# Clipping in place of Relu in one activation, short copies handed to ScalarE, and low parts of g subtracted on GpSimd

## Chip, cores and metric

The kernel runs on one core of one Trainium2 chip. The metric is device time in microseconds, the median over runs.

## The reference

Sliding-window attention with sink tokens, then two feed-forward nets on its output, all in float32:

```python
keep = (pos_k < 4) | ((rel >= 0) & (rel < 128))        # 2 batches, 8 heads, 768 tokens, head size 64
a = softmax(where(keep, q @ k.T / 8, -1e9));  x = a @ v  # x: 1536 tokens x 512
h = x @ w_in                                            # 512 x 2048
g = where(h >= 1, h, where(h <= -1, 0, (h + 1)**2 / 4));  y = g @ w_out
out = (sigmoid(y @ w_gate) * (y @ w_val)) @ w_out2      # hidden size 1536
```

## The kernel before

Every large product is made of three float32r products: each operand is held as a high part (its value rounded to float32r) and a low part (value minus high part), and high x high, low x high and high x low are added in PSUM (`product`, L612 to L614). High parts are made by a cast, low parts by a subtraction. Weights come from HBM through a staging buffer of 3 slots; ScalarE casts the high part (L990), GpSimd subtracts the low part (L1097).

The 1536 tokens are worked on in three tiles t of 512. The attention of a tile is 32 units (a head and a block of 128 queries), grouped in jobs (a head and its 2 to 4 blocks); a pair is the two heads of 128 columns of x. The attention of t = 0 runs alone. The attention of t = 1 runs beside the first net on t = 0, that of t = 2 beside the first net on t = 1; then come the first net on t = 2 and the whole second net, with no attention.

The class `Order` writes one list of steps for all engines, each with its queue in order. The list is paced by TensorE: a net's chunk f (128 hidden columns) has four up steps (one for each k-block) and four down steps; each of them is a place. `up` and `down` call `tick`, which moves the place on and puts in whatever is due: every third place a weight cut, and the attention's stages at (unit's begin + lag). Units begin every 3.5 places beside the net, and the lags stand in the tables ALONE and BESIDE. The down steps of chunk f come behind the up steps of chunk f + 2. In `activate` a chunk's elementwise work is placed: bend at once, combine 2, high_g 3 and low_g 4 places later.

What these stages do, by engine (first net):

- ScalarE: high_q (cast of queries, L911), exp (L940), copy of the transposed probabilities (L949), high_x (L977), weight casts (L990), bend: half = Relu(0.5 h + 0.5) out of the bank (L999), high_g (L1008).
- VectorE: neg (scores + bias, with the maximum, L800), high_k (cast of keys, L759), copy for units with sinks (L809, output probT), gather of sink columns (L819), norm: row sum + 1e-9 (L840), reciprocal (L843), product into x_tokens (L849), low_x (L856), combine: min(half, 1) x half (L869), then max with the bank into g_full (L876), and low_g (L881).
- GpSimd: low_q (L1059), low_k (L1067), overlay of sink and window columns (L1088), low parts of weights (L1097); before the list, two masks and memsets (L1033, L1035, L1073, L1074).
- TensorE: scores (L635, L636), turn (transposes, L650), weigh (L668), turn_sinks (L680), turn_x (L704).

In GpSimd's `low_q` the engine waits for all of its own earlier subtractions. half and g_full have 2 buffers, the parts of g 3.

Of the kernel before, what the change touches and what calls it, by code (L numbers as in the profile page):

```python
# [13 lines left out]
P = 128  # L14
TILE = 512
SINKS = 4
# [133 lines left out]
class Order:  # L150
# [125 lines left out]
    def attention(self, t, pace, **lag):  # L276
# [9 lines left out]
        for m, u in enumerate(units):  # L286
# [33 lines left out]
            if last and j == geo.jobs_of(t, kc)[-1]:  # L320
                place(at, "norm", pair)
# [45 lines left out]
    def activate(self, net, t, f):  # L367
        g = len(self.g_no)
        self.g_no[(net, t, f)] = g
        self.have("combine", g - 2)  # L370
        self.put("bend", g, net, t, f)
# [10 lines left out]
        for places, action in ((2, combine), (3, lambda: self.put("high_g", g)), (4, lambda: self.put("low_g", g))):  # L382
# [27 lines left out]
    def lay_out(self):  # L410
# [6 lines left out]
        early.append((.5, 1, lambda: self.add("later_masks")))  # L417
        for n, at in enumerate(FIRST_STAGES):
# [58 lines left out]
def build(nc, qT, kT, v, both_limits, w_in, w_mid, w_gate, w_val, w_out, out, x_general):  # L477
# [10 lines left out]
    with ctx:  # L488
# [68 lines left out]
        for name in ("s_ready", "s_filler", "s_const", "s_zeroed", "s_small", "s_flag", "s_mask", "s_warm", "d_limits",  # L557
# [3 lines left out]
                     "d_w2", "s_weight_high_scalar", "s_weight_high_vector", "s_weight_low", "s_up", "s_down", "s_half", "s_square", "s_full",  # L561
# [171 lines left out]
        def _(e):  # L733
# [44 lines left out]
            for step in order.steps:  # L778
# [7 lines left out]
                elif kind == "high_k":  # L786
# [25 lines left out]
                elif kind == "gather":  # L812
# [23 lines left out]
                elif kind == "norm":  # L836
                    pair, = at
                    i, u = pair % 2, geo.last_unit(geo.jobs_of(*divmod(pair, KC))[-1])
                    own.wait_ge("s_exp", u + 1)
                    vec.tensor_scalar(rinv[:, i, :, :], rsum[:, i, :, :], 1e-9, None,  # L840
                                      ALU.add).then_inc(sem["s_inverse"], 1)
# [16 lines left out]
                elif kind == "cut" and order.cut_by[at[0]][0] == "vector":  # L858
# [3 lines left out]
                                    wstage[:, n % STAGES, :]).then_inc(sem["s_weight_high_vector"], 1)  # L862
                elif kind == "combine":
# [4 lines left out]
                    if net == 0:  # L868
# [522 lines left out]
```

## Time and profile before

| | us |
|---|---|
| median of 3 runs | 699.6 (695.36 to 700.37) |
| the profiled execution | 699.86 |
| its span, first to last instruction | 698.1 |
| TensorE busy | 671.2 |
| VectorE, ScalarE, GpSimd busy | 304.8, 290.2, 289.3 |

A profile shows one execution. PE is TensorE, PEld its weight loads, DVE VectorE, ACT ScalarE, POOL GpSimd, SP the engine that issues most transfers. L12 is line 12 of the kernel. PEclk is the granted TensorE clock as a share of full speed. "Idle before" is an engine's time without work just ahead of an instruction, and behind the arrow stands what ended it.

### The profile page before, as it was taken

What the parts mean: (1) busy time and instruction counts of PE and PEld (TensorE: products, weight loads), DVE (VectorE), ACT (ScalarE), POOL (GpSimd) and SP (SyncE); (2) the same over time, 40 slices, a digit from 0 to 9 for tenths busy, and PEclk for the clock granted to TensorE, in tenths of its full rate; (3) what the DMA queues carried; (4) which work ended last, traced back from release to release, by engine and by line L of the source; (5) the groups of instructions that cost most, each with busy time, mean ns of one, the idle gap of its engine ahead of it and who ended that gap; (6) DMA issues with size and microseconds to landing.
All of it is one profiled execution on the core that took longest, in us unless ns stands there. A gap on an engine that the chain in (4) does not pass through costs nothing.

```text
span 698.1 us, 9063 instructions
## 1 busy us (share of the span) xinstructions
PE 671.2 (96%) x3219; PEld 546.7 (78%) x3219; DVE 304.8 (44%) x618; ACT 290.2 (42%) x647; POOL 289.3 (41%) x266
## 2 busy tenths in 40 slices
PE   6997999998899998999999999999999999999998
PEld 4876878777687886878888888888888888888886
DVE  6757566674676667557455341111121111211111
ACT  4865455655544565445455451112321122321122
POOL 5676556673644776346687640002220002300021
PEclk9999999999999999999999999999999999999999
DMA  4563233444322221224454430002130002310011
GB/s 135 174 168 109 70 97 103 118 131 113 89 78 62 88 76 52 71 76 121 120 162 138 135 111 0 1 1 60 46 120 1 1 0 63 123 42 1 0 31 60
DMA packets 66846, 54.89 MB, mean 79 GB/s; under 512 B 4656, under 2 KB 54192, under 8 KB 66800
## 3 DMA queue, kind: packets, MB, share of 16 engines
q1 hardware_dynamic: 66112, 53.91, 26.9%
q8 instruction: 26, 0.43, 0.2%
q10 hardware_dynamic: 688, 0.39, 0.2%
q14 instruction: 20, 0.16, 0.1%
HBM read 54.81 MB, written 3.15 MB: 83 GB/s over the span
## 4 chain that ended last, share of the span: by engine, by line
PE 80%; DVE 9%; ACT 3%; DMA 3%; POOL 2%; issue 2%; DVEq 0%; ACTq 0%
PE bank L612 23%; PE bank L614 23%; PE bank L613 23%; PE bank L668 4%; DVE half_activated L869 2%; PE bank L635 2%; PE bank L650 2%; POOL weight_low_early L1097 1%; PE bank L636 1%; DVE g_full L876 1%; DMA weight_stage<-in_w_in 1%; POOL weight_low_late L1097 1%; PE bank L704 1%; DMA weight_stage<-in_w_gate 1%; DVE g_low L881 1%
## 5 line engine op out<-in xcount | busy, mean ns | idle before, releaser
L1097 POOL TENSOR_TENSOR weight_low_early<-weight_stage,weight_high_early 128x512 fp32r<-128x512 f32 x122 | 165.5, 1364 | 298.4 <-ACT weight_high_early L990 295.6
L876 DVE TENSOR_TENSOR g_full<-bank,half_activated 128x512 f32<-128x512 f32 x84 | 58.1, 691 | 206.3 <-PE bank L614 189.4
L612 PE MATMUL bank<-x_high,weight_high_early 128*128 128x512 f32 x324 | 131.9, 407 | 0.1
L614 PE MATMUL bank<-x_high,weight_low_early 128*128 128x512 f32 x324 | 128.2, 396 | 0.0
L613 PE MATMUL bank<-x_low,weight_high_early 128*128 128x512 f32 x324 | 127.9, 395 | 0.0
L1008 ACT CAST g_high<-g_full 128x512 fp32r<-128x512 f32 x84 | 52.1, 620 | 136.6 <-DVE g_full L876 135.3
L881 DVE TENSOR_TENSOR g_low<-g_full,g_high 128x512 fp32r<-128x512 f32 x84 | 69.4, 826 | 42.9 <-ACT g_high L1008 42.7
L990 ACT CAST weight_high_early<-weight_stage 128x512 fp32r<-128x512 f32 x117 | 70.4, 616 | 42.3 <-PE bank L614 19.0
L612 PE MATMUL bank<-g_high,weight_high_early 128*128 128x512 f32 x192 | 78.6, 409 | 0.0
L614 PE MATMUL bank<-g_high,weight_low_early 128*128 128x512 f32 x192 | 75.2, 391 | 0.0
L613 PE MATMUL bank<-g_low,weight_high_early 128*128 128x512 f32 x192 | 75.2, 391 | 0.0
L614 PEld LDWEIGHTS bank<-x_high,weight_low_early 128*128 128x128 f32 x324 | 61.7, 190 | 13.6
L612 PEld LDWEIGHTS bank<-x_high,weight_high_early 128*128 128x128 f32 x324 | 62.0, 191 | 11.1 <-POOL weight_low_early L1097 0.9
L613 PEld LDWEIGHTS bank<-x_low,weight_high_early 128*128 128x128 f32 x324 | 61.9, 191 | 10.3
L940 ACT ACTIVATE prob<-neg_scores,neg_max 128x260 f32<-128x260 f32 (+1 forms) x96 | 47.4, 494 | 43.1 <-DVE neg_max L800 42.6
L869 DVE SCALAR_TENSOR_TENSOR half_activated<-half_activated 128x512 f32<-128x512 f32 x48 | 46.3, 965 | 37.2 <-ACT half_activated L999 36.9
L1002 ACT ACTIVATE half_activated<-bank 128x512 f32<-128x512 f32 x36 | 21.5, 598 | 98.6 <-PE bank L614 98.6
L613 PE MATMUL bank<-x_low,weight_high_late 128*128 128x512 f32 x156 | 61.7, 395 | 0.0
L614 PE MATMUL bank<-x_high,weight_low_late 128*128 128x512 f32 x156 | 61.6, 395 | 0.0
L612 PE MATMUL bank<-x_high,weight_high_late 128*128 128x512 f32 x156 | 61.6, 395 | 0.0
L668 PEld LDWEIGHTS bank<-values,probT 128*128 128x128 f32 x352 | 51.9, 193 | 10.4 <-issue 3.0
L668 PE MATMUL bank<-values,probT 128*128 128x64 f32 x352 | 51.9, 267 | 1.3 <-ACT probT L949 0.8
(102 smaller groups left out, 1041.8 us busy)
## 6 DMA issues: line engine op xcount, KB each, us to landing
weight_stage<-in_w_mid SPq DMA_DIRECT2D x42, 256.0 KB, 2.8
weight_stage<-in_w_in SPq DMA_DIRECT2D x40, 256.0 KB, 2.8
weight_stage<-in_w_out SPq DMA_DIRECT2D x22, 256.0 KB, 2.7
weight_stage<-in_w_gate SPq DMA_DIRECT2D x18, 256.0 KB, 2.8
weight_stage<-in_w_val SPq DMA_DIRECT2D x18, 256.0 KB, 2.9
out<-out_stage SPq DMA_DIRECT2D x12, 256.0 KB, 2.1
k_raw<-in_kT SPq DMA_DIRECT2D x16, 165.0 KB, 3.1
q_raw<-in_qT SPq DMA_DIRECT2D x15, 128.0 KB, 3.2
```

Of the source, the lines that this page charges most:

```text
L612: ten.matmul(dst, lhs[0], rhs[0], start=first, stop=False)
L613: ten.matmul(dst, lhs[0], rhs[1], start=False, stop=False)
L614: return ten.matmul(dst, lhs[1], rhs[0], start=False, stop=last)
L668: done = ten.matmul(o[:, place * P + h * HD:place * P + (h + 1) * HD], probT[:, u % PTN, c * P:(c + 1) * P], values[:, pair % VALUES, base ...
L869: vec.scalar_tensor_tensor(out=half[:, i, :], in0=half[:, i, :], scalar=1.0, in1=half[:, i, :], op0=ALU.min, op1=ALU.mult).then_inc(sem["s ...
L876: vec.tensor_tensor(gfull[:, i, :], bk[:, :], half[:, i, :], ALU.max if net == 0 else ALU.mult).then_inc(sem["s_full"], 1)
L881: vec.tensor_tensor(gl[:, g % GDEPTH, :], gfull[:, g % 2, :], gh[:, g % GDEPTH, :].bitcast(F32), ALU.subtract).then_inc(sem["s_g_low"], 1)
L940: sca.activation(prob[:, i, n, cols], negS[:, u % 4, cols], ACT.Exp, bias=nmax[:, i, n:n + 1], scale=-1.0, accum_out=rsum[:, pair % 2, pla ...
L990: sca.copy(slot_high[slot], wstage[:, n % STAGES, :]).then_inc(sem["s_weight_high_scalar"], 1)
L1002: sca.activation(half[:, i, :], bk[:, :], ACT.Sigmoid).then_inc(sem["s_half"], 1)
L1008: sca.copy(gh[:, g % GDEPTH, :], gfull[:, g % 2, :]).then_inc(sem["s_g_high"], 1)
L1097: gps.tensor_tensor(slot_low[slot], wstage[:, n % STAGES, :], slot_high[slot].bitcast(F32), ALU.subtract).then_inc(sem["s_weight_low"], 1)
```

## The change

- bend (first net): VectorE clips the bank to [-1, 1] into half (new step limit, put just ahead of bend), and ScalarE squares 0.5 x half + 0.5 in place; max with the bank is as before.
- low_g of chunks 0 to 31 (the first net on t = 0 and 1) goes from VectorE to GpSimd. GpSimd's low_q waits for those too.
- high_k and gather of the jobs with t = 1 and 2, and the sum + 1e-9 (new step sum), go from VectorE to ScalarE.
- The memsets of the cut sinks' tiles and the table of shares are made at 13 and 15 of the attention alone instead of before the list.
- Lags in ALONE and BESIDE change, and the places of combine, high_g and low_g: 1.8, 3 and 5.4 for the first net on t = 0 and 1, else 0, 3.6 and 6.

```diff
-ALONE = dict(scores=0, neg=.5, exp=1, high_q=.1, high_k=.1, low_q=.6, low_k=.6, load=1, gather=1.9, turn_sinks=3.2, copy_sinks=3.5, weigh_sinks=4.3, turn=2.1, copy=2.5,
-             weigh=4, norm=4.6, turn_x=6.3, high_x=6.6, low_x=7.1, values=4.1, sinks=1.5)
-BESIDE = dict(scores=0, neg=0.3, exp=1.2, high_q=1.1, high_k=-1.5, low_q=0.95, low_k=1.75, load=5.2, gather=4.2, turn_sinks=5.8, copy_sinks=7.5,
-              weigh_sinks=8, turn=5, copy=5.1, weigh=8.3, norm=8.6, turn_x=10.5, high_x=10.8, low_x=10.7, values=10.6, sinks=9.9, cut_sinks=-3,
-              low_sinks=6.3, overlay=1)
+ALONE = dict(sum=3.6, scores=0, neg=0.5, exp=1, high_q=0.1, high_k=0.2, low_q=0.6, low_k=0.6, load=1.4, gather=1.9, turn_sinks=2.2, copy_sinks=3.5,
+             weigh_sinks=4.3, turn=2.1, copy=2.4, weigh=3.7, norm=4.6, turn_x=5.8, high_x=6, low_x=7.1, values=4.1, sinks=1.5)
+BESIDE = dict(sum=2, scores=0, neg=0.3, exp=1.2, high_q=0.5, high_k=-1.5, low_q=-1.85, low_k=1.55, load=6.2, gather=5.2, turn_sinks=5.8,
+              copy_sinks=7.5, weigh_sinks=8, turn=5, copy=5.1, weigh=8.1, norm=7.6, turn_x=10.5, high_x=9.8, low_x=10.7, values=10.6, sinks=9.9,
+              cut_sinks=-3.2, low_sinks=5.7, overlay=-0.8)
+LOW_GS = 32
+LATER_ZEROS, LATER_SHARES = 13, 15
+PLACES_0 = dict(combine=1.8, high_g=3, low_g=5.4)
+PLACES_1 = dict(combine=0, high_g=3.6, low_g=6)
...
+        if net == 0:
+            self.put("limit", g, net, t, f)
         self.put("bend", g, net, t, f)
...
-        for places, action in ((2, combine), (3, lambda: self.put("high_g", g)), (4, lambda: self.put("low_g", g))):
+        at = PLACES_0 if net == 0 and t < 2 else PLACES_1
+        for places, action in ((at["combine"], combine), (at["high_g"], lambda: self.put("high_g", g)),
+                               (at["low_g"], lambda: self.put("low_g", g))):
...
+                elif kind == "limit":
+                    g, net, t, f = at
+                    bk = bank[order.bank[("up", net, t, f, "in")]]
+                    own.wait_ge("s_up", order.up_no[(net, t, f, "in")])
+                    if g >= 2:
+                        own.wait_ge("s_full", g - 1)
+                    vec.tensor_scalar(half[:, g % 2, :], bk[:, :], -1.0, 1.0, ALU.max, ALU.min).then_inc(sem["s_limited"], 1)
...
                     if net == 0:
-                        vec.scalar_tensor_tensor(out=half[:, i, :], in0=half[:, i, :], scalar=1.0, in1=half[:, i, :],
-                                                 op0=ALU.min, op1=ALU.mult).then_inc(sem["s_square"], 1)
-                        own.wait_ge("s_square", g + 1)
...
                     if net == 0:
-                        sca.activation(half[:, i, :], bk[:, :], ACT.Relu, bias=one_half[:, 0:1],
+                        own.wait_ge("s_limited", g + 1)
+                        sca.activation(half[:, i, :], half[:, i, :], ACT.Square, bias=one_half[:, 0:1],
                                        scale=0.5).then_inc(sem["s_half"], 1)
...
+                elif kind == "sum":
+                    pair, = at
+                    i, u = pair % 2, geo.last_unit(geo.jobs_of(*divmod(pair, KC))[-1])
+                    own.wait_ge("s_exp", u + 1)
+                    if pair >= 2:
+                        own.wait_ge("s_norm", pair - 1)
+                    sca.activation(rinv[:, i, :, :], rsum[:, i, :, :], ACT.Copy, bias=1e-9).then_inc(sem["s_inverse"], 1)
...
+                elif kind == "low_g" and at[0] < LOW_GS:
+                    g, = at
+                    own.wait_ge("s_g_high", g + 1)
+                    own.wait_ge("s_low_q", queries[0])
+                    if g >= GDEPTH:
+                        own.wait_ge("s_down", 4 * (g - GDEPTH + 1))
+                    lows_of_g[0] = g + 1
+                    gps.tensor_tensor(gl[:, g % GDEPTH, :], gfull[:, g % 2, :], gh[:, g % GDEPTH, :].bitcast(F32),
+                                      ALU.subtract).then_inc(sem["s_g_low"], 1)
```

## Rows read from the trace of the kernel before

**Rows 1.** The page, busy time: us, share of the span, instructions of each engine.

```profile
PE 671.2 (96%) x3219; PEld 546.7 (78%) x3219; DVE 304.8 (44%) x618; ACT 290.2 (42%) x647; POOL 289.3 (41%) x266
```

**Rows 2.** Busy time by stage: stretch, its length, busy us, PEclk, DMA share, GB/s.

```profile
0.00:48.70 48.70, 42.03 (x279) 33.94 (x279) 32.86 (x119) 35.16 (x118) 32.78 (x38) 0.96 0.56 156
48.70:189.00 140.30, 129.46 (x663) 103.76 (x662) 86.78 (x191) 76.85 (x192) 85.81 (x85) 0.98 0.39 108
189.00:305.00 116.00, 110.05 (x582) 90.44 (x582) 78.06 (x174) 60.72 (x139) 61.60 (x63) 0.99 0.24 69
305.00:421.00 116.00, 115.89 (x508) 95.10 (x507) 57.61 (x62) 59.05 (x101) 74.81 (x55) 1.00 0.44 125
```

**Rows 3.** Waits of PE, 48.7 to 305 us: in total, times, longest.

```profile
PE bank L635 <- DVE probT L809: 6.5, 5, 3.9
PE bank L704 <- DVE x_tokens L849: 4.0, 6, 1.2
PE bank L650 <- DVE neg_max L800: 3.0, 5, 1.6
PE bank L635 <- DVE prob_sinkT_cut L833: 1.7, 7, 0.2
```

**Rows 4.** Timeline of PE, three instructions with the idle time before them.

```profile
10.64 0.36 PE L635 MATMUL bank<-k_high,q_cut 128*128 128x260 f32 x1 [2.81 <-DVE q_cut L764]
64.51 0.36 PE L635 MATMUL bank<-k_high,q_cut 128*128 128x260 f32 x1 [3.86 <-DVE probT L809]
192.18 0.38 PE L650 MATMUL bank<-identity,prob 128*128 128x128 f32 x1 [1.63 <-DVE neg_max L800]
```

**Rows 5.** Busy time in four short stretches, columns as in rows 2.

```profile
66.00:68.00 2.00, 2.00 (x9) 1.81 (x8) 1.22 (x6) 1.87 (x5) 1.25 (x3) 0.50 0.20 57
68.00:70.00 2.00, 2.00 (x8) 1.62 (x8) 0.80 (x2) 0.69 (x1) 2.00 (x3) 0.65 0.82 238
...
192.00:194.00 2.00, 1.82 (x5) 1.55 (x6) 1.77 (x5) 1.76 (x5) 1.14 (x2) 0.57 0.03 7
194.00:196.00 2.00, 2.00 (x8) 1.65 (x7) 1.72 (x5) 0.00 (x0) 1.47 (x2) 0.58 0.60 184
```

**Rows 6.** Groups of DVE, 48.7 to 305 us: busy, mean ns | idle before.

```profile
L869 DVE SCALAR_TENSOR_TENSOR half_activated<-half_activated 128x512 f32<-128x512 f32 x32 | 29.0, 907 | 11.6 <-ACT half_activated L999 11.4
L881 DVE TENSOR_TENSOR g_low<-g_full,g_high 128x512 fp32r<-128x512 f32 x32 | 24.1, 752 | 6.3 <-ACT g_high L1008 6.0
L759 DVE CAST k_high<-k_raw 128x264 fp32r<-128x264 f32 (+2 forms) x23 | 16.0, 697 | 0.0
L819 DVE COPY prob_sink<-prob 128x8 f32<-128x8 f32 (+1 forms) x16 | 7.6, 476 | 0.1
L840 DVE TENSOR_SCALAR row_inverse<-row_sum 128x8 f32<-128x8 f32 x8 | 5.3, 664 | 0.7 <-ACT prob L940 0.7
```

**Rows 7.** Two lines of DVE, 48.7 to 305 us: ns at least/median/most.

```profile
L869 DVE SCALAR_TENSOR_TENSOR half_activated<-half_activated x32: 679/693/1820, 56.6 to 301.8; 128x512 f32<-128x512 f32 x32
...
L876 DVE TENSOR_TENSOR g_full<-bank,half_activated x32: 691/691/692, 57.5 to 302.6; 128x512 f32<-128x512 f32 x32
```

**Rows 8.** Groups of POOL, 48.7 to 305 us, columns as in rows 6.

```profile
L1097 POOL TENSOR_TENSOR weight_low_early<-weight_stage,weight_high_early 128x512 fp32r<-128x512 f32 x53 | 72.8, 1377 | 28.7 <-ACT weight_high_early L990 28.1
...
L1088 POOL TENSOR_TENSOR prob<-prob 128x128 f32<-128x128 f32 x48 | 25.2, 524 | 41.5 <-ACT prob L940 39.5
L1059 POOL TENSOR_TENSOR q_cut<-q_raw,q_cut 64x256 fp32r<-64x256 f32 (+1 forms) x23 | 22.8, 990 | 33.3 <-ACT q_cut L911 31.1 <-POOL weight_low_early L1097 2.1
```

**Rows 9.** Groups of the whole run, by shape, columns as in rows 6.

```profile
L1002 ACT ACT_TABLE_LOAD x1 | 1.3, 1283 | 0.0
...
L916 ACT CAST k_high<-k_raw 128x264 fp32r<-128x264 f32 x2 | 0.8, 412 | 1.3 <-DMA k_raw<-in_kT 1.3
```

**Rows 10.** Timeline at the start: begin, us, instruction.

```profile
6.78 2.84 DVE L773 TENSOR_SCALAR key_below_n_sink<-key_position,limits_float 128x128 f32<-128x128 f32 x1
...
7.73 1.80 POOL L1074 MEMSET values_sink_cut<- 96x2048 f32 x1
```

More of the change, by code:

```diff
@@ L320, in attention @@
             if last and j == geo.jobs_of(t, kc)[-1]:
+                place(at, "sum", pair)
                 place(at, "norm", pair)
@@ L417, in lay_out @@
         early.append((.5, 1, lambda: self.add("later_masks")))
+        early.append((LATER_ZEROS, 6, lambda: self.add("zero")))
+        early.append((LATER_SHARES, 6, lambda: self.add("shares")))
         for n, at in enumerate(FIRST_STAGES):
@@ L785, in _ @@
                     vec.tensor_copy(bias2[:, 1, 0:SINKS], kept[:, 0:SINKS]).then_inc(sem["s_mask"], 1)
-                elif kind == "high_k":
+                elif kind == "high_k" and geo.job(at[0])[2] == 0:
                     high_k(*at)
@@ L811, in _ @@
                                       ALU.mult).then_inc(sem["s_probT_laid"], 1)
-                elif kind == "gather":
+                elif kind == "gather" and geo.job(at[0])[2] == 0:
                     j, = at
@@ L877, in _ @@
                                       ALU.max if net == 0 else ALU.mult).then_inc(sem["s_full"], 1)
-                elif kind == "low_g":
+                elif kind == "low_g" and at[0] >= LOW_GS:
                     g, = at
                     own.wait_ge("s_g_high", g + 1)
+                    own.wait_ge("s_g_low", LOW_GS)
                     vec.tensor_tensor(gl[:, g % GDEPTH, :], gfull[:, g % 2, :], gh[:, g % GDEPTH, :].bitcast(F32),
@@ L926, in _ @@
                     high_q(*at)
+                elif kind == "high_k" and geo.job(at[0])[2] >= 1:
+                    later_k(*at)
+                elif kind == "gather" and geo.job(at[0])[2] >= 1:
+                    j, = at
+                    s, hb, t, b, qbs, k0 = geo.job(j)
+                    pair, h, sinks = geo.pair_of(j), hb % geo.per, geo.outside(qbs)
+                    own.wait_ge("s_exp", geo.last_unit(j) + 1)
+                    own.wait_ge("s_sinks_turned", pair - 1)
+                    own.wait_ge("s_gather", geo.with_sinks(j) - 1)
+                    sca.copy(psink[:, pair % 2, 0:len(sinks) * geo.per * SINKS].rearrange(
+                        "p (n h s) -> p n h s", h=geo.per, s=SINKS)[:, :, h, :],
+                             prob[:, j % 2, sinks[0]:len(qbs), SINK]).then_inc(sem["s_gather"], 1)
+                elif kind == "sum":
[5 more added lines that the diff above has]
+                    sca.activation(rinv[:, i, :, :], rsum[:, i, :, :], ACT.Copy, bias=1e-9).then_inc(sem["s_inverse"], 1)
                 elif kind == "exp":
@@ L1033, in _ @@
             gps.memset(vsink[:], 0.0).then_inc(sem["s_zeroed"], 1)
-            gps.memset(shares[:], 1.0).then_inc(sem["s_zeroed"], 1)
-            own.wait_ge("s_zeroed", 2)
-            gps.affine_select(out=shares[:, 0, :], in_=shares[:, 0, :], compare_op=ALU.is_gt, fill=0.0, base=0,
-                              pattern=[[-1, P]], channel_multiplier=1).then_inc(sem["s_shares"], 1)
-            gps.affine_select(out=shares[:, 1, :], in_=shares[:, 1, :], compare_op=ALU.is_ge, fill=0.0, base=0,
-                              pattern=[[1, P]], channel_multiplier=-1).then_inc(sem["s_shares"], 1)
-            lows, queries, overlays = [0], [0], [0]
+            lows, queries, overlays, zeroed, lows_of_g = [0], [0], [0], [1], [0]
             def low_q(j, n=0):
```

43 lines of the change are left out of this document (30 added, 13 removed).

## The prediction

> **What bounds the kernel now.** I read the page's busy shares first, then busy time by stage, then who TensorE waited for, then its clock, and last the groups of the three engines that serve it (DVE, ACT, POOL). TensorE (PE) is busy for 671.2 of 698.1 us and the other three for about 290 to 305 each [rows 1], so only the hidden parts of PE's own time and its gaps can be won. By stage [rows 2] the run falls in two halves. From 305 us on, where only the two feed-forward nets run, PE has 0.1 us of gaps in 116, and all that follows is of the same kind: no gap is left there to win. Ahead of it lie 48.7 us of attention alone (PE idle 6.7 us) and the two stretches in which the attention of the next 512 tokens runs beside the first net (48.7 to 189 and 189 to 305): idle 10.8 and 6.0 us, together 16.8. The whole case is about these 305 us.
>
> The waits of PE over those two stretches name VectorE (DVE) nearly alone: 6.5 us for probT, 4.0 for x_tokens, 3.0 for neg_max, 1.7 for the low part of the sinks [rows 3], 15.2 of the 16.8. Two gaps stand out in the timeline, 3.86 us ending at 64.51 and 1.63 us ending at 192.18 [rows 4]. Right behind each of them the granted clock falls to 0.50, the lower level, 1.2 GHz [rows 5]. From 66 us it reads 0.50 over 2 us and 0.65 over two more, so 2 + 2 x 0.35 / 0.5 = 3.4 us at half speed, 1.7 us lost; from 192 us it reads 0.57 and 0.58, 2 x (0.43 + 0.42) = 1.7 us lost again.
>
> Why is DVE late when it is busy for only 165 of these 256 us? Its queue is in order, and its long instructions between two SBUF tiles stretch: L869 takes 679 ns at best and 1820 at worst [rows 7], a mean of 907, and L881, L759, L819 and L840 (eight columns, 664 ns) are long for the same reason [rows 6]. L876, with an operand in PSUM, keeps to 691 or 692 ns [rows 7]. Of L869's 29.0 us, 32 x (907 - 679) ns = 7.3 us are stretch. GpSimd (POOL) holds them up: at the start L773 needs 2.84 us for 128 columns and ends at 9.62, just behind POOL's 1.80 us memset that ends at 9.53 [rows 10].
>
> **The change, part by part.** (1) *The bend.* L869 (29.0 us in the two stretches [rows 6]) goes. In its place DVE clips the bank to [-1, 1] (limit) and ACT squares that. The limit has no row; its nearest are L876, the same shape out of a bank, 691 to 692 ns, and from below L869's best, 679 ns [rows 7]. I take 691: 32 x 0.691 = 22.1 us, and as it reads PSUM it should stretch as little as L876 does. Square on ACT reads SBUF in place of a bank; I take it at no change to Relu. The number of hand-overs rises by one (DVE, ACT, DVE, ACT, then POOL), but a chunk's low part is due 5.4 places behind its up products, and its first down product comes 16 places behind them. A place (one of a chunk's four up steps or four down steps) is 116 / 128 = 0.9 us here, so ten of them are 9 us, and none of this chain's length is on the path.
>
> (2) *Low parts of g on POOL* (g below 32, just these two stretches). DVE loses L881, 24.1 us. POOL gains 32 instructions of L1097's shape: 1.377 us each [rows 8], 44.1 us; at L881's rate on DVE it would be 24.1. I take 44.1.
>
> (3) *Short copies to ACT* from the second attention pass on: k_high (L759, 16.0 us of DVE), gather (L819, 7.6) and the sum's first step (L840, 5.3). ACT's price is bounded by L916, 412 ns for 264 columns [rows 9], taken in proportion for 396 and 660 columns: 8 x 0.41 + 7 x 0.62 + 8 x 1.03 = 15.9 us, and at most 24 x 0.41 = 9.9 for the others: 25.8 at most, some 17 if most of an instruction is its fixed part. ACT goes from 137.6 us [rows 2] to at most 163 of 256, so the work finds room; what waits behind it in ACT's queue is exp, by half a microsecond at a time, against five places (about 4.5 us) between scores and turn.
>
> So DVE goes from 164.8 to 164.8 - 29.0 - 24.1 - 16.0 - 7.6 - 5.3 + 22.1 = 104.9 us, 41% of the stretch, and loses the instructions that stretched most. POOL goes from 147.4 to 191.5.
>
> (4) *Places.* norm is due a place earlier (7.6 for 8.6) with turn_x unmoved at 10.5: a good part of the 4.0 us for x_tokens should go. On POOL's queue overlay (1 to -0.8) and low_q (0.95 to -1.85) move ahead, so POOL now stands and waits for exp and for ACT's query copy, and the weight cuts, low_k and low_g queue behind. PE waits for those cuts; they lie some 17 places ahead of their use.
>
> (5) *Memsets.* Two memsets (0.3 and 1.8 us) leave the start. L773 can then end with POOL's k_low near 7.6 instead of 9.62, and with it the query cut for which PE waits 2.81 us [rows 4]: 2.0 us won. They come back in the attention alone, where one long memset can hold a DVE copy once; I charge 0.5 (bounds 0 and 1.8). Net 1.5.
>
> *The sum.* Of the DVE waits I take as gone: probT 6.5 less 0.7, neg_max 3.0 less 0.5, x_tokens 4.0 less 1.5, and 0.3 of small ones; the sinks' 1.7 stay, as that chain is bank to ACT to DVE and no part of it changes. That is 5.8 + 2.5 + 2.5 + 0.3 = 11.1. The two clock pieces behind the big gaps: 2 x 1.7 = 3.4. The start: 1.5. Together 16.0. From the profiled execution's 699.9 us (698.1 of span and 1.8 around it), which is 0.3 above the median of the runs shown, that gives 683.9, so 684. The lower bound: all 16.8 us of gaps, all that the clock costs in these 305 us (48.7 x 0.04 + 140.3 x 0.02 + 116 x 0.01 = 5.9 [rows 2]) and 2.0 at the start, 24.7 in all: 675.2, and a microsecond less for matmuls that stall with no gap on record: 674.
>
> *Two rules weighed.* The rows show that POOL and a DVE instruction between SBUF tiles hold each other up, at L773 and L869 [rows 7, 10]. The Trainium skill, SBUF — State Buffer, "SBUF: two separate sides", says the two share one port pair as an exclusive lock, taken by a GpSimd instruction or by a DVE one with two SBUF inputs or in a two-port mode; the trace agrees. By that rule the moved work is good twice, since L869 and L881 stop asking for the lock. Against the change speaks the Trainium skill, GPSIMD Engine Reference, "Engine selection": elementwise work with two inputs belongs on VectorE, as GpSimd is about twice as slow. The trace agrees here too, 1.377 against 0.752 us; what it would cost is the first rival below.
>
> **Rivals.** *POOL becomes the bound (slower).* POOL waited 109 us in the two stretches, 256.3 - 147.4 [rows 2]: 41.5 before the overlays, 33.3 before low_q, nearly all the rest before weight cuts [rows 8]. With 191.5 us of work there is room for 64.8 us of waiting in 256.3, and for 50.3 at the forecast's length. The earlier places of overlay and low_q are ones at which POOL stands still for ACT. Should those two waits stay as they are (74.8 us), the stretch becomes 191.5 + 74.8 = 266.3, 10.0 longer, and with the start's 1.5 back the time is 708.4. It decides from 64.8 us of waiting on. For it: the queue is in order. Against it: a POOL that is later waits less for ACT, as exp is then done, and waiting of a lightly loaded engine is mostly being early. Chance 0.10.
>
> *POOL eats most of the gain (about no change).* The waits shrink to 60 us: the stretch is 251.5, 4.8 shorter, with the start 6.3: 693.6. PE's waits would then be for low parts of weights, k_low or overlays in place of DVE. Chance 0.17.
>
> *ACT switches tables.* If Square weren't in the table that exp uses, each chunk would need two loads of 1.283 us [rows 9]: 64 x 1.283 = 82 us more on ACT, 163 + 82 = 245 us of 256, and in front of the exps: 715 or so. Against it: Relu and Copy shared exp's table all through this stretch. Chance 0.03.
>
> *The gaps only shift (little gain).* DVE's waits are partly chains of latency (PE, DVE, ACT, POOL, PE), and DVE now stands at limit until PE ends a chunk. If only the two big gaps go with their clock pieces: 5.5 + 3.4 + 1.5 = 10.4, 689.5, which is still inside the forecast's side. Counted in it.
>
> **How the numbers follow.** Forecast and its smaller form (674 to 692.5) 0.66; below 674, 0.04; around no change 0.17; slower by POOL 0.10, by tables 0.03. The range leaves out 0.04 below and about 0.14 above 698: 674 to 698. A measurement of this kernel tells about 1% (7 us) from no change, as the three runs lie within 5.0 us. Faster by over 1% is below 692.6: 0.70. Within 1%: 0.18. Slower than 706.6: 0.12.
>
> **What would show it.** Right: PE idle in the two stretches near 5 us instead of 16.8, hardly any wait for probT or neg_max, the clock at 1.00 behind 60 and 190 us, DVE near 105 us there, POOL near 190, L773 under 1 us, the stage from 305 us on as long as before. Wrong: PE waiting for weight_low, k_low, q_cut or overlaid prob; table loads beside the exps; DVE's limit longer than 0.7 us; or PE's gaps at the same instructions as before although DVE is free, which would mean latency and not DVE's load.

## The result, and the profile after

The changed kernel takes 693.74 us (median of 20 runs, 691.64 to 695.61) against 697.64 us (20 runs, 695.36 to 700.37) for the kernel before: ratio 0.9943 [0.9929, 0.9957], 3.9 us faster where 16 were forecast, and by the bound of the prediction no change that counts (within 1%). The profiled executions say 5.2 us: 694.65 with a span of 692.9 against 699.86 with 698.1. The execution of before from which the forecast was made lay 2.2 us above the median of the 20.

The page of the changed kernel, busy time: us, share of the span, instructions of each engine.

```profile
PE 669.2 (97%) x3218; PEld 544.8 (79%) x3219; DVE 237.9 (34%) x534; ACT 303.8 (44%) x699; POOL 316.3 (46%) x298
```

Against [rows 1] VectorE has lost 66.9 us of work, GpSimd and ScalarE have gained 27.0 and 13.6. By stage, the changed kernel, columns as in [rows 2]:

```profile
0.00:48.70 48.70, 43.34 (x286) 33.93 (x288) 31.73 (x115) 36.14 (x124) 34.26 (x38) 1.00 0.59 163
48.70:189.00 140.30, 129.11 (x664) 104.17 (x662) 55.78 (x148) 84.64 (x223) 98.70 (x101) 0.96 0.38 106
189.00:305.00 116.00, 113.02 (x600) 93.35 (x601) 54.97 (x140) 65.54 (x158) 77.91 (x79) 1.00 0.26 73
305.00:421.00 116.00, 115.19 (x504) 94.09 (x503) 47.12 (x63) 59.85 (x101) 70.76 (x53) 1.00 0.43 121
```

In the stretch from 48.7 to 305 us the work moved as forecast: DVE 55.78 + 54.97 = 110.8 us where 104.9 was forecast (164.8 before), POOL 176.6 where 191.5 was (147.4), ACT 150.2 where at most 163 was (137.6). But PE is idle for 11.2 + 3.0 = 14.2 us there, after 16.8 before [rows 2], where I had forecast about 5. From 189 to 305 the gaps did halve, 6.0 to 3.0. From 48.7 to 189 they did not: 10.8 to 11.2, and the clock there is lower than before, 0.96 for 0.98.

What PE waited for in those two stretches, in total, times, longest, the changed kernel:

```profile
PE bank L663 <- DVE neg_max L813: 7.0, 4, 5.6
PE bank L648 <- DVE prob_sinkT_cut L846: 1.8, 7, 0.4
PE bank L648 <- DVE probT L822: 0.9, 3, 0.5
PE bank L717 <- DVE x_tokens L859: 0.8, 1, 0.8
```

Against [rows 3]: probT fell from 6.5 to 0.9 and x_tokens from 4.0 to 0.8, both as forecast. neg_max rose from 3.0 to 7.0, and 5.6 of that is one gap. The timeline around it, all engines, begin and duration in us, with the idle time before an instruction in brackets (L1096 is low_q, L925 high_q, L1156 a weight's low part, L1123 the low part of g, L889 combine, L813 neg):

```profile
59.12 0.82 ACT L1012 CAST values_sink_cut<-values_sink 16x256 fp32r<-16x256 f32 x2
...
59.97 0.40 ACT L925 CAST q_cut<-q_raw 64x256 fp32r<-64x256 f32 x1
...
60.45 0.72 POOL L1096 TENSOR_TENSOR q_cut<-q_raw,q_cut 64x256 fp32r<-64x256 f32 x1 [1.52 <-ACT q_cut L925]
...
61.24 1.26 POOL L1156 TENSOR_TENSOR weight_low_early<-weight_stage,weight_high_early 128x512 fp32r<-128x512 f32 x1
...
62.46 1.26 POOL L1123 TENSOR_TENSOR g_low<-g_full,g_high 128x512 fp32r<-128x512 f32 x1
...
63.83 0.69 DVE L889 TENSOR_TENSOR g_full<-bank,half_activated 128x512 f32<-128x512 f32 x1 [5.81 <-POOL g_low L1123]
...
64.44 0.42 DVE L813 CUSTOM_DVE_ANT_0 neg_scores<-bank,bias_rest 128x260 f32<-128x260 f32 x1
...
65.01 0.45 PE L663 MATMUL bank<-identity,prob 128*128 128x128 f32 x1 [5.61 <-DVE neg_max L813]
```

Read it from the end. PE stands 5.61 us until neg_max is there. neg is a 0.42 us instruction that is queued behind combine, and combine stood 5.81 us for a low part of g: g_full has two buffers, so combine of a chunk must wait until the low part two chunks earlier has been taken out of its buffer. That low part now lies in GpSimd's queue behind low_q and a weight cut; low_q stood 1.52 us for ScalarE's cast of the queries, and that cast stood behind the two cuts of the sinks. TensorE is held up by GpSimd, and VectorE, which the view names, is only the messenger. Here, where the net starts, chunks follow each other with no down steps between them, so combine of chunk 2 comes early. The clock in and behind this gap, changed kernel, columns as in [rows 5]:

```profile
62.00:64.00 2.00, 0.00 (x0) 0.00 (x0) 0.17 (x1) 0.00 (x0) 1.73 (x2) 0.80 0.25 73
64.00:66.00 2.00, 0.99 (x3) 0.92 (x4) 1.71 (x5) 1.45 (x5) 0.24 (x1) 0.50 0.88 260
66.00:68.00 2.00, 2.00 (x6) 1.52 (x6) 0.69 (x1) 0.79 (x2) 2.00 (x3) 0.50 0.00 0
68.00:70.00 2.00, 2.00 (x9) 1.71 (x8) 1.04 (x3) 1.26 (x4) 1.75 (x3) 0.50 0.00 0
168.00:170.00 2.00, 1.16 (x7) 1.02 (x8) 0.69 (x1) 0.00 (x0) 0.45 (x1) 0.75 0.57 175
170.00:172.00 2.00, 2.00 (x8) 1.61 (x7) 0.87 (x2) 0.59 (x1) 0.00 (x0) 0.50 0.35 103
...
192.00:194.00 2.00, 2.00 (x13) 1.72 (x13) 0.58 (x2) 0.70 (x3) 1.87 (x2) 1.00 0.27 78
```

The clock falls while PE still stands, and the level of 1.2 GHz lasts until 70 us: 3.4 us lost, twice the 1.7 of before [rows 5]. At 192 us, where before had a piece, the clock is at 1.00, but a new piece stands at 169 to 172 us (1.7 us lost, with the 0.90 that follows up to 174). The kernel before had two more pieces that neither the prediction nor [rows 5] names:

```profile
12.00:14.00 2.00, 2.00 (x9) 1.55 (x7) 1.48 (x4) 1.83 (x7) 1.31 (x1) 0.50 0.77 203
...
50.00:52.00 2.00, 2.00 (x6) 1.60 (x5) 0.00 (x0) 0.62 (x1) 0.92 (x1) 0.50 0.77 212
```

Each cost 1.7 us, and both are gone in the changed kernel.

The groups behind the terms of the prediction, 48.7 to 305 us of the changed kernel, columns as in [rows 6]:

```profile
L879 DVE TENSOR_SCALAR half_activated<-bank 128x512 f32<-128x512 f32 x33 | 22.6, 689 | 14.9 <-PE bank L627 14.9
...
L889 DVE TENSOR_TENSOR g_full<-bank,half_activated 128x512 f32<-128x512 f32 x33 | 22.8, 690 | 22.3 <-ACT half_activated L1037 16.0 <-POOL g_low L1123 5.8
...
L1037 ACT ACTIVATE half_activated<-half_activated,one_half 128x512 f32<-128x512 f32 x33 | 23.9, 724 | 44.6 <-DVE half_activated L879 44.6
...
L937 ACT CAST k_high<-k_raw 128x264 fp32r<-128x264 f32 (+2 forms) x23 | 12.7, 552 | 0.0
...
L966 ACT ACTIVATE row_inverse<-row_sum 128x8 f32<-128x8 f32 x8 | 1.7, 208 | 0.0
...
L1156 POOL TENSOR_TENSOR weight_low_early<-weight_stage,weight_high_early 128x512 fp32r<-128x512 f32 x53 | 68.4, 1292 | 15.9 <-ACT weight_high_early L1030 15.3
L1123 POOL TENSOR_TENSOR g_low<-g_full,g_high 128x512 fp32r<-128x512 f32 x32 | 41.2, 1289 | 2.3 <-ACT g_high L1048 1.6
```

Every price is near the forecast: limit 689 ns (691), low part on GpSimd 1289 (1377), and GpSimd's own weight cuts fell from 1377 [rows 8] to 1292 ns with most of VectorE's instructions between SBUF tiles gone. What is not in the forecast stands behind the bars: combine's 16.0 us of waiting for ScalarE's Square, and its 5.8 for GpSimd.

The start went as forecast. The changed kernel's timeline, VectorE's key mask (L773 of before) and PE's first scores for queries:

```profile
6.40 0.28 DVE L786 TENSOR_SCALAR key_below_n_sink<-key_position,limits_float 128x128 f32<-128x128 f32 x1
...
8.31 0.36 PE L648 MATMUL bank<-k_high,q_cut 128*128 128x260 f32 x1 [0.82 <-DVE q_cut L777]
```

The mask takes 0.28 us for 2.84 [rows 10] and PE's wait is 0.82 for 2.81 [rows 4], ending at 8.31 for 10.64.

### The profile page after: what moved, and what is told of

It is laid out like the page before. It is cut to its first block, busy times and chain, and to the rows that moved or that the text cites. A ratio compares the mean times of both kernels' runs of the same rounds, so it can differ in the third digit from the quotient of the medians.

```text
span 692.9 us, 9220 instructions
## 1 busy us (share of the span) xinstructions
PE 669.2 (97%) x3218; PEld 544.8 (79%) x3219; DVE 237.9 (34%) x534; ACT 303.8 (44%) x699; POOL 316.3 (46%) x298
## 4 chain that ended last, share of the span: by engine, by line
PE 67%; POOL 3%; DMA 3%; ACT 2%; DVE 2%; issue 2%; DVEq 0%; POOLq 0%; ACTq 0%
PE bank L625 21%; PE bank L627 21%; PE bank L626 21%; PE bank L681 2%; POOL weight_low_early L1156 1%; DMA weight_stage<-in_w_out 1%; PE bank L648 1%; DMA weight_stage<-in_w_in 1%; POOL weight_low_late L1156 1%; DVE half_activated L879 1%; PE bank L663 1%; ACT weight_high_early L1030 1%; ACT half_activated L1037 1%; PE bank L649 1%; PE bank L717 0%
## 5 line engine op out<-in xcount | busy, mean ns | idle before, releaser
L1156 POOL TENSOR_TENSOR weight_low_early<-weight_stage,weight_high_early 128x512 fp32r<-128x512 f32 x122 | 158.4, 1306 | 287.4 <-ACT weight_high_early L1030 285.4
L889 DVE TENSOR_TENSOR g_full<-bank,half_activated 128x512 f32<-128x512 f32 x84 | 58.0, 691 | 252.8 <-PE bank L627 192.2
L1037 ACT ACTIVATE half_activated<-half_activated,one_half 128x512 f32<-128x512 f32 x48 | 34.7, 723 | 56.5 <-DVE half_activated L879 56.3
L895 DVE TENSOR_TENSOR g_low<-g_full,g_high 128x512 fp32r<-128x512 f32 x52 | 41.6, 801 | 41.6 <-ACT g_high L1048 41.6
```

The source lines that it names most:

```text
L889: vec.tensor_tensor(gfull[:, i, :], bk[:, :], half[:, i, :], ALU.max if net == 0 else ALU.mult).then_inc(sem["s_full"], 1)
L895: vec.tensor_tensor(gl[:, g % GDEPTH, :], gfull[:, g % 2, :], gh[:, g % GDEPTH, :].bitcast(F32), ALU.subtract).then_inc(sem["s_g_low"], 1)
L1037: sca.activation(half[:, i, :], half[:, i, :], ACT.Square, bias=one_half[:, 0:1], scale=0.5).then_inc(sem["s_half"], 1)
L1156: gps.tensor_tensor(slot_low[slot], wstage[:, n % STAGES, :], slot_high[slot].bitcast(F32), ALU.subtract).then_inc(sem["s_weight_low"], 1)
```

## The experiments

Each kernel is timed beside the kernel before on the same chip, and ratios are to that. Where a kernel is set against the changed one, it is by the difference of the two ratios, times the 697.6 us of before; medians from different chips would say up to 0.9 us more.

**1. Is it the low parts on GpSimd?** All of them go back to VectorE, at the new places:

```diff
-LOW_GS = 32
+LOW_GS = 0
```

> The changed kernel, but all low parts of g stay on VectorE (this one part undone, places and the rest as changed). Theory A: the gap at 65 us goes here too, GpSimd falls from 191 to about 150 us of work beside the attention, VectorE rises from 105 to about 130, and the time is that of the first experiment give or take 2 us: the move to GpSimd was not needed for the gain. Rival B (VectorE's load is what PE waited for, so the move is worth its price): it is slower than the first experiment by over 3 us, by waits for probT and neg_max.

688.28 us against 697.86: 0.9877 [0.9851, 0.9902]. That is 0.66% or 4.6 us better than the changed kernel, and the intervals lie apart. The rows of this run: its busy time from 48.7 to 305 us, and its gap at the same instruction.

```profile
48.70:305.00 256.30, 246.33 (x1294) 201.81 (x1293) 140.12 (x327) 155.99 (x390) 147.78 (x153) 0.99 0.33 94
```

```profile
61.13 0.30 PE L663 MATMUL bank<-identity,prob 128*128 128x128 f32 x1 [1.90 <-DVE neg_max L813]
```

The gap shrank by 3.7 us, and PE's idle time is 10.0 us in place of 14.2, with 29 us more work on VectorE. The clock cost 1.7 us over these 256 us, in place of 5.1 (summed over stretches of 2 us). So the move of the low parts, the part of the change that frees VectorE most, is the part that costs.

**2. Only the first three?** If the cost is the start of the net, three low parts on VectorE are enough (FIRST_DVE = 3; GpSimd's first one waits for these):

```diff
-                elif kind == "low_g" and at[0] >= LOW_GS:
+                elif kind == "low_g" and not FIRST_DVE <= at[0] < LOW_GS:
...
-                elif kind == "low_g" and at[0] < LOW_GS:
+                elif kind == "low_g" and FIRST_DVE <= at[0] < LOW_GS:
```

> The changed kernel, but the low parts of g of the first three chunks are made by VectorE; those of chunks 3 to 31 stay on GpSimd. Theory A (GpSimd's queue holds up VectorE where the first net starts: max of chunk 2 waits for the low part of chunk 0, and that stands behind a query cut and a weight cut): PE's 5.61 us gap ending at 65.01 goes nearly whole (under 1.5 us left) and with it the 1.2 GHz piece from 63.2 to 70.0 us, which costs 2.5 us: 6 to 8 us less than the changed kernel, about 686.5. Rival B (the start of the net is a chain of latencies, and GpSimd only happens to be last in it): the gap keeps over 3 us, with VectorE or ScalarE last, as the kernel before had 3.86 us there, and the time falls by under 3 us, to 691 or more.

689.03 us: 0.9887 [0.9865, 0.9908]. The same gap is 1.90 us here too, ending at 61.14. The time is 0.56% or 3.9 us better than the changed kernel: the first three low parts carry most of the 4.6 us of experiment 1; the other 29 on GpSimd cost nothing that can be told (0.9887 and 0.9877), and bring nothing either.

**3. The buffer or the queue?** A third buffer for g_full (chunks below 32) lets combine run a chunk further ahead of the low parts, which stay on GpSimd:

```diff
-                    if g >= 2:
-                        own.wait_ge("s_g_low", g - 1)
-                    vec.tensor_tensor(gfull[:, i, :], bk[:, :], half[:, i, :],
+                    if g >= 3:
+                        own.wait_ge("s_g_low", g - 2 if g < 32 else g - 1)
+                    vec.tensor_tensor(full(g), bk[:, :], half[:, i, :],
```

> The changed kernel with a third buffer for g_full in chunks 0 to 31, so that the max of a chunk waits for the low part three chunks back, not two. Theory A: VectorE's 5.8 us of waiting for g_low goes, but the first down product of the net needs the low part of chunk 0 itself, which is done at 63.7 us while PE would be there at about 60.6: a gap of some 3 us stays with GpSimd's g_low named; 2 to 4 us less than the changed kernel, 690 to 692. Rival B (the buffer alone is what costs): the gap goes whole, 686 to 687. Rival C (the chain is no cause): no difference, 693 to 695.

692.01 us: 0.9931 [0.9913, 0.9950], not told from the changed kernel. VectorE is free, and PE meets the late low part itself, one step later:

```profile
63.74 0.50 PE L629 MATMUL bank<-g_high,weight_high_early 128*128 128x512 f32 x1 [3.39 <-POOL g_low L1128]
```

So the buffer is only the way by which the delay travels; what is late is the low part in GpSimd's queue. With the low parts on VectorE as well (the edits of experiment 1 and of this one):

> The changed kernel with all low parts of g on VectorE and the third g_full buffer. In the second experiment a 1.90 us gap was left at 61 us, where VectorE's max of chunk 2 stood behind ScalarE's cast and the low part of chunk 0. Theory A (that chain is what is left there): the gap falls under 1 us, and 1 to 2 us come off the second experiment's 688.3. Rival (VectorE's queue itself is in order, so the low part of chunk 0 stands ahead of the max anyway): no difference, within 1 us of 688.3.

688.67 us: 0.9878 [0.9854, 0.9902], the ratio of experiment 1 with the same gap (1.91 us). So the 1.9 us left there is no wait for a buffer of g_full.

**4. Is GpSimd's order the reason?** Only low_q and overlay go back to their old lags; low parts stay on GpSimd:

```diff
-BESIDE = dict(sum=2, scores=0, neg=0.3, exp=1.2, high_q=0.5, high_k=-1.5, low_q=-1.85, low_k=1.55, load=6.2, gather=5.2, turn_sinks=5.8,
+BESIDE = dict(sum=2, scores=0, neg=0.3, exp=1.2, high_q=0.5, high_k=-1.5, low_q=0.95, low_k=1.55, load=6.2, gather=5.2, turn_sinks=5.8,
...
-              cut_sinks=-3.2, low_sinks=5.7, overlay=-0.8)
+              cut_sinks=-3.2, low_sinks=5.7, overlay=1)
```

> The changed kernel with GpSimd's query cut and overlay at their old places (0.95 and 1 for -1.85 and -0.8); low parts of g stay on GpSimd. Theory A (the early query cut stands and waits for ScalarE ahead of the low part of chunk 0, 1.5 us, and itself takes 0.7): the gap at 65 us shrinks from 5.6 to 3 to 4 us and the time falls by 2 to 4 us. Rival (the early places save overlays and scores from being late): the gap shrinks, but PE's other waits for low_k, overlay or query grow as much, and the time is the same or higher.

689.42 us: 0.9889 [0.9869, 0.9909]. Without touching where any work is done, two lags give back 0.54%, 3.8 us (0.9943 less 0.9889). The gap at the start is 3.14 us, not 1.9. PE's idle time from 48.7 to 305 us is 10.8 us in place of 14.2: 2.2 of the 3.4 us came ahead of 75 us and 1.2 behind it, and the clock cost 3.4 us there in place of 5.1. With only low_q back, the first of the two lines:

> The changed kernel with only GpSimd's query cut back at its old place (0.95 for -1.85); the overlay stays early. Theory A (the query cut that waits for ScalarE is what stands ahead of chunk 0's low part): the gap at 65 us falls from 5.6 to 3.1 as in the eighth experiment, and the time is its 689.4 give or take 1 us. Rival (the early overlay costs): over 692, the gap above 4.5 us.

692.46 us: 0.9945 [0.9923, 0.9967], no better than the changed kernel, although the gap at the start fell to 2.89 us. PE's waits from 48.7 to 305 us of this run show why:

```profile
PE bank L663 <- DVE neg_max L813: 4.2, 4, 2.9
PE bank L648 <- POOL k_low L1104: 2.5, 3, 1.4
```

k_low was waited for 0.7 us in the changed kernel and 2.5 here. The longest of these waits, 1.41 us ending at 96.72, shows the way. GpSimd stood 4.00 us for an overlay that is still early, and low_g, low_q, a weight cut and k_low followed without a pause:

```profile
91.72 0.46 POOL L1147 TENSOR_TENSOR prob<-prob 128x128 f32<-128x128 f32 x1 [4.00 <-ACT prob L980]
...
95.71 0.75 POOL L1104 TENSOR_TENSOR k_low<-k_raw,k_high 128x264 fp32r<-128x264 f32 x1
```

My expectation that low_q alone explains the loss fell. With both lags back the loss is gone; whether overlay alone would do it, no run shows.

**5. Do the two remedies add up?** Old GpSimd lags with all low parts on VectorE, and with the first three on VectorE:

> The changed kernel with all low parts of g on VectorE (second experiment, 688.3) and GpSimd's query cut and overlay at the old places as well (eighth, 689.4). Theory A (both take away the same thing: low parts standing behind GpSimd's early waits): together they win no more than each alone, 687 to 690. Rival (two separate costs of 5.4 and 4.3 us): they add up, 684 to 685.

> The first experiment (low parts of the first three chunks on VectorE, 689.0) with GpSimd's query cut and overlay at the old places. Theory A: the gap at 61 us was 1.90 us with VectorE's own chain in it, so the order on GpSimd can't shorten it further, and the rest gains as in the eighth experiment or nothing: 687 to 689. Rival (the order costs all along the attention, not at the start alone): 685 to 686.5, with PE's gaps between 75 and 300 us under 6 us where the first experiment had 8.3.

689.46 us, 0.9885 [0.9861, 0.9909], and 688.16 us, 0.9868 [0.9843, 0.9893]. They do not add up: each takes away the same delay. The second is the fastest kernel of the study, 0.75% below the changed one's ratio, but its interval overlaps with those of experiments 1, 2 and 4.

**6. Is VectorE's load still a limit?** The prediction took PE's waits for VectorE as a matter of load. Experiment 5's first kernel does the low parts on VectorE; this one is the same with most of them left out (a signal in place of the subtraction):

```diff
+                    if 3 <= g < 32:
+                        vec.nop().then_inc(sem["s_g_low"], 1)
+                        continue
```

> This kernel leaves out the low parts of g of chunks 3 to 31 altogether (VectorE only signals, the buffers keep old values); the rest is the eleventh experiment (689.5). So neither VectorE nor GpSimd has these 29 instructions, some 21 us less on VectorE. Theory A'' (with the other moves made, VectorE's load is no longer what PE waits for; the gaps that are left are chains of latency through several engines): 688 to 690, the gaps between 75 and 300 us stay within 1.5 us of the eleventh experiment's 7.8. Rival (my forecast: each us off VectorE still shortens PE's gaps): 686 or less, gaps under 5 us.

688.59 us: 0.9885 [0.9863, 0.9908], the ratio of the kernel that does them. Busy time from 48.7 to 305 us, first the kernel that does them, then the one that leaves them out:

```profile
48.70:305.00 256.30, 245.64 (x1290) 200.98 (x1289) 139.48 (x325) 155.24 (x389) 148.27 (x152) 0.99 0.33 93
```

```profile
48.70:305.00 256.30, 246.54 (x1296) 202.19 (x1295) 118.59 (x299) 156.07 (x391) 143.46 (x153) 0.99 0.34 94
```

20.9 us less of VectorE buy 0.9 us of PE's gaps (10.7 to 9.8) and no time that can be told (each interval reaches 0.24%, 1.7 us, to either side). So at 140 us VectorE's load is hardly a limit any more, and taking it from 140 to 111, which is what the low parts' move does, has little to win. Most of the 9.8 us of gaps that are left are not due to these instructions.

**7. The parts one by one, on the kernel before.** The bend alone, at the old places:

```diff
+        if net == 0:
+            self.put("limit", g, net, t, f)
         self.put("bend", g, net, t, f)
```

(with Square for Relu and min x half gone, as in the change)

> The kernel before with only the bend changed: VectorE clips the bank, ScalarE squares, places as before (limit right ahead of bend). Theory A (VectorE's load and its stretched instructions make the gaps): L869's 29 us give way to 22, the gap at 64.5 us shrinks from 3.86 to about 2.5 as its 1.76 us instruction is gone, and perhaps one 1.2 GHz piece: 2 to 5 us less than before. Rival (the chain gained a hand-over and VectorE and ScalarE now wait for each other at each chunk): within 1 us of before or slower.

698.65 us against 696.59: 1.0036 [1.0016, 1.0056], slower. Two groups of VectorE and two waits of PE in this run, 48.7 to 305 us:

```profile
L886 DVE TENSOR_TENSOR g_low<-g_full,g_high 128x512 fp32r<-128x512 f32 x32 | 27.0, 843 | 8.1 <-ACT g_high L1013 7.8
L881 DVE TENSOR_TENSOR g_full<-bank,half_activated 128x512 f32<-128x512 f32 x32 | 22.1, 691 | 17.2 <-ACT half_activated L1002 16.6
```

```profile
PE bank L706 <- DVE x_tokens L851: 5.2, 6, 1.9
PE bank L637 <- DVE probT L811: 4.1, 5, 2.2
```

VectorE is busy for 157.9 us in place of 164.8, as forecast, but stands 16.6 us at combine for Square (11.4 us at the old instruction for Relu [rows 6]), and the low parts stretch from 752 to 843 ns. The waits of PE for x_tokens went up from 4.0 to 5.2 us, but those for probT fell from 6.5 to 4.1, and its idle time from 48.7 to 305 us is 16.8 us as before. So the longer wait at combine is shown, and that it is what makes the kernel slower is not: the lost 0.36% stands in no gap of PE.

The low parts alone:

```diff
-                elif kind == "low_g":
+                elif kind == "low_g" and at[0] >= LOW_GS:
```

> The kernel before with only the low parts of g of chunks 0 to 31 on GpSimd, at the kernel before's places (4 behind the chunk) and with its order on GpSimd. Theory A (GpSimd's queue holds up VectorE at the net's start): the gap at 64.5 us grows from 3.86 to 5 us or more with VectorE waiting for g_low, while 24 us less on VectorE win at most 2 us elsewhere: 0 to 5 us more than before. Rival (VectorE's load was what PE waited for): 3 us or more less than before.

694.73 us: 0.9960 [0.9941, 0.9979], faster. On the kernel before, with VectorE at 165 us and the old order of GpSimd, the same move helps that costs 4.6 us in the changed kernel. The gap of 3.86 us [rows 4] is gone, with none over 1.2 us between 55 and 75 us: there it was VectorE that was late.

The short copies alone (high_k and gather of later tiles, and the sum, on ScalarE):

```diff
-                elif kind == "high_k":
+                elif kind == "high_k" and geo.job(at[0])[2] == 0:
...
-                elif kind == "gather":
+                elif kind == "gather" and geo.job(at[0])[2] == 0:
...
+                    sca.activation(rinv[:, i, :, :], rsum[:, i, :, :], ACT.Copy, bias=1e-9).then_inc(sem["s_inverse"], 1)
```

> The kernel before with only the short copies moved: high_k and gather of the jobs with t of 1 and 2, and the sum's first step, on ScalarE; the memsets, the bend, the low parts and all places as before. Theory A' (what is left of my forecast: VectorE's load matters only where several of its instructions stand behind each other, at the net's start and at x_tokens): VectorE is some 28 us less busy beside the attention, the waits for x_tokens (4.0 us) fall by half as L840 goes, 1 to 3 us less than before. Rival (VectorE's load is all that matters): 28 us less load should win as much as the low parts' 24 us did in the sixth experiment (2.8 us) or more, 3 us or more.

695.63 us against 696.86: 0.9981 [0.9962, 1.0001], at most a little. x_tokens is waited for 1.8 us in place of 4.0, but the gap near 62 us stays (3.71 us).

**8. All three at the old places.** Bend, low parts and short copies on the kernel before, with its lags, its places for combine, high_g and low_g, and its memsets at the start:

> The kernel before with all three moves (bend, low parts on GpSimd, short copies on ScalarE), but every place and lag as before and the memsets at the start. Theory A (the new places on GpSimd and the moved low parts do not go together, and the places are what cost): it reaches the changed kernel's 693.7 or better though the memsets' 2 us are missing: 691 to 694. Rival (the new places win most of what is won): 695 to 699.

691.88 us: 0.9918 [0.9894, 0.9942]. The parts one by one come to +0.36 - 0.40 - 0.19 = -0.23%; together they give -0.82%. So the parts help each other; which pair does, and whether the bend pays once VectorE has been emptied, no run shows. The low parts on GpSimd hurt little here: the timeline of this run at the place of the big gap.

```profile
63.07 0.69 DVE L880 TENSOR_TENSOR g_full<-bank,half_activated 128x512 f32<-128x512 f32 x1 [1.78 <-POOL g_low L1121]
```

1.78 us of VectorE's time in place of 5.81, and PE has no gap of 1 us between 55 and 70 us. The changed kernel, with all new places and with the gain at the start on top, is at 0.9943: the places of the change together are worth nothing or less (the intervals just overlap). The cost lies in the two lags of experiment 4: with only these at their old values it is 0.9889, below this kernel's 0.9918 (intervals overlapping), so the other places and the later memsets are not what costs.

**9. The memsets.** Back ahead of the list:

```diff
-LATER_ZEROS, LATER_SHARES = 13, 15
+LATER_ZEROS, LATER_SHARES = -2, -1
```

> The changed kernel with the moved memsets made at the start again (this one part undone). Theory A (the 1.8 us memset holds VectorE's L773-like instruction at the start): that instruction takes 2.8 us again, PE waits 2.8 us again ahead of 11 us, and the attention alone loses its 0.96 us gap at 27.4 us: 1 to 3 us more than the changed kernel, up to 4 if the 1.2 GHz piece at 11.4 us returns. Rival (the start is hidden): within 0.5 us of the changed kernel.

695.48 us: 0.9968 [0.9949, 0.9987], 0.25% or 1.7 us above the changed kernel's ratio, with intervals that overlap a little. The size fits the forecast's 1.5. The first rows of this run:

```profile
6.61 0.27 DVE L786 TENSOR_SCALAR key_below_n_sink<-key_position,limits_float 128x128 f32<-128x128 f32 x1
...
8.01 1.80 POOL L1128 MEMSET values_sink_cut<- 96x2048 f32 x1
...
8.55 1.60 DVE L796 COPY bias_second<-bias_rest 128x128 f32<-128x128 f32 x1
```

The mask takes 0.27 us although the long memset is back, as it now ends before the memset begins; in the kernel before it was still running when the memset began [rows 10]. The memset now holds up the copy of the bias two instructions on: 1.60 us, where the changed kernel has 0.22. So the forecast's mechanism is there with another victim. Behind it come a gap of 1.39 us ending at 11.42 us and a stretch at the low clock:

```profile
14.00:16.00 2.00, 2.00 (x9) 1.65 (x8) 0.38 (x4) 1.29 (x6) 1.24 (x1) 0.50 0.04 8
```

PE's idle time ahead of 48.7 us is the changed kernel's, 5.3 for 5.4 us; what the profiled execution lost there is this clock piece, 1.7 us.

## Why the prediction was wrong

The side was right and nearly every price near; the size was wrong: 16.0 us forecast, 3.9 measured (5.2 between the profiled executions). By its own steps:

- **Step 1, "none of this chain's length is on the path": this failed, and it is the main fault.** I had compared the chain with the chunk's own down products, 16 places away, and not with what stands behind it in the queues. The 16 places hold later in the net; the first down step of chunk 0 comes behind the up steps of chunk 3, 9 places on. Combine of chunk g also needs the low part of chunk g - 2 out of g_full, and neg of the attention stands behind combine. So the low part's due time is two chunks on, which at the start of the net, with no down steps in between, is a few microseconds. There VectorE stood 5.81 us and PE 5.61, and the clock was low until 70 us. Of the 8.5 us by which the gaps missed the forecast (11.1 less 2.6), neg_max is 6.5. The rest of the step (22.6 us for limit, 22.1 forecast) held; that the bend alone makes the kernel slower (1.0036) fits the same fault without GpSimd, one hand-over more and 16.6 us of waiting at combine, but is not shown to come from it.
- **Step 2, low parts on GpSimd.** Forecast 44.1 us on GpSimd, measured 41.2; 24.1 off VectorE, as forecast. The value was wrong: I counted freed VectorE time as gain. With the bend and the short copies done, VectorE has room without it (experiment 6), and the move adds a dependence on a queue that waits for ScalarE: 4.6 us by experiment 1, 3.9 of it in three instructions (experiment 2).
- **Step 4, places.** I had written that with the earlier lags GpSimd "now stands and waits for exp and for ACT's query copy", and that the weight cuts behind it are 17 places ahead of use. True of the weight cuts; the low parts of g in the same queue are not 17 places ahead. The two lags cost 3.8 us (experiment 4), largely the same delay as in step 2, as the two remedies do not add up (experiment 5). The part on norm held: x_tokens 4.0 to 0.8.
- **The sum, "11.1 us of DVE waits gone".** From 48.7 to 305 us 2.6 went (16.8 to 14.2), and 0.7 came back behind 305 us, a wait for a low part of a weight. probT and x_tokens went as forecast (5.6 and 3.2 of it); neg_max was to fall by 2.5 and rose by 4.0; and the gaps outside the four waits named in [rows 3] and above went from 1.6 to 3.7. With the big delay taken away, 9.8 to 10.8 us of gaps remain, twice the forecast's 5, and experiment 6 shows that 21 us less of VectorE's load hardly touch them. Those kernels gain 7.7 to 9.2 us, still no more than about half of the 16. The prediction had such a case as "the gaps only shift" (10.4 us gained) and put it on its own side.
- **The clock, 3.4 us.** In the profiled executions it gave 1.7. Summed over stretches of 2 us, it cost 6.8 us in the first 305 us of before, in four pieces of 1.7 (the prediction's 5.9 goes by stage means rounded to 0.01), and 5.1 after: three pieces went (12, 50 and 192 us), one doubled (65 us) and one is new (169 us). The term was also sized on an execution with more of these pieces than most. Its mean granted clock is 0.990; 68 executions of the kernel before, timed beside the experiments, have 0.990 (7 of them) to 0.998, with a median of 0.995, and the changed kernel's 20 have 0.992 to 0.997, with a median of 0.993. Between the median executions the clock gave nothing back.
- **The start, 1.5 us.** PE's idle time ahead of 48.7 us fell by 1.3, and experiment 9 gives 1.7. The size held. Experiment 9 shows the same memset holding up a copy of VectorE in place of the mask, and its price there is a piece of clock and not idle time of PE, so the step's way is right only in part.

In the profiled executions the terms come to 1.3 + 2.6 - 0.7 + 1.7 = 4.9 of 5.2 us; the other 0.3 us I can assign to no row. Of the rivals, "POOL eats most of the gain" had the time (693.6) and the engine, but not the mechanism: it had GpSimd's waits shrinking to 60 us over the whole stretch by load; GpSimd was idle 256.3 - 176.6 = 79.7 us there, and lost TensorE's time by its order, mostly at one place. That its time was met is luck. PE's waits named DVE; weight_low, k_low and overlays come to 0.8, 0.7 and 0.4 us. "POOL becomes the bound" did not come near. No table load appeared beside the exps.

Of the two rules weighed, the Trainium skill, GPSIMD Engine Reference, "Engine selection" (elementwise work with two inputs belongs on VectorE, as GpSimd is about twice as slow) pointed at the right part: 1.289 against 0.752 us an instruction, and putting it back is 4.6 us faster. But it is not the price that decided, since the same move alone on the kernel before is 0.4% faster. The Trainium skill, SBUF — State Buffer, "SBUF: two separate sides" (a lock on the port pair that both engines share) agrees with GpSimd's weight cuts going from 1377 to 1292 ns when most of VectorE's instructions between SBUF tiles left, and from 1339 to 1292 ns when only its 29 low parts are left out (experiment 6).

What stays open: what makes up the last 9.8 us of gaps, why the bend alone is slower, and how much of the loss is overlay's, which was not put back alone. Nor was the place of low_g itself (5.4 for 4). A tighter pacing of the net's first chunks was not tried.

## What to carry to other kernels

An instruction that goes to another in-order queue takes that queue's waits with it: before moving it, list what it will stand behind, what waits for its result and what stands behind that waiter, and do it for the tightest place (here the first three chunks of a net) and not for the average. Once an engine has room, further work taken off it can be worth next to nothing; test that by leaving the work out. Moves that share an engine don't add up, so what one is worth must be measured with the others in.

## What the runs showed of the hardware

- Square on ScalarE, 128x512 from SBUF, took 724 ns, and a sum over eight columns 208 ns, where VectorE's mean for the same eight columns was 664 ns [rows 6]; beside exp neither brought a table load.
- The level of 1.2 GHz appeared within a gap of 5.6 us, and also at 169 us, behind gaps of 0.35, 0.46 and 0.84 us, in a stretch where PE had been busy for 1.16 of 2 us. Taking out one gap (192 us) took out its piece, but a new one came elsewhere, so pieces of clock could not be counted off one by one.
- VectorE's 128x512 clip out of PSUM took 689 ns in the mean and 693 at most, with GpSimd busy for 69% of that stretch.
- A VectorE copy between SBUF tiles, 128x128, took 1.60 us beside GpSimd's 1.80 us memset and 0.22 us without it. GpSimd is slowed too: its 128x512 subtractions took 1339 ns in the mean, and 1292 with 29 of VectorE's subtractions left out.
